# Score products by alternating row halves, one weight piece and two masks at other places, and the last sums in two parts a step

## The chip, the cores and the metric

The kernel runs on one core of one Trainium2 chip. The metric is the device time of that core in microseconds (us), the median of several executions. TensorE (PE) multiplies, VectorE (DVE), ScalarE (ACT) and GpSimd (POOL) work on rows of 128 partitions, SyncE (SP) issues most of the transfers. The engines run their own instruction streams in order and wait for one another by semaphores.

## The reference

Three stages follow one another, all in float32: a gated linear attention with a decaying state over 4 sequences of 768 tokens (8 heads of 48), a dense layer pair with the activation h·tanh(softplus(h)), and a mixture of 8 experts in which every expert gets exactly 384 of the 3072 tokens.

```python
def _attn_ref(r, k, v, w, u):            # (4, 8, 768, 48)
    for t in range(S):
        cur = einsum('bhd,bhe->bhde', u[None] * kt, vt)
        y[:, :, t] = einsum('bhd,bhde->bhe', rt, state + cur)
        state = wt[:, :, :, None] * state + einsum('bhd,bhe->bhde', kt, vt)

def _moe_ref(x, w_in, w_out):            # x (3072, 384), w_in (384, 2048)
    h = x @ w_in
    g = h * tanh(log1p(exp(h)))
    return g @ w_out

def _moe2_ref(x, w_gate, w1, w2):        # 8 experts, w1 (8, 384, 1024)
    # tokens go to experts by descending logit until an expert has 384
    out[mask] = maximum(x[mask] @ w1[e], 0) @ w2[e]
```

## The kernel before

**The tokens** are taken in 24 chunks of 128 (six to a sequence). Two chunks are a turn of the first stage; there are 12 turns (`NI`), each with 16 slots (`SLOTS`). Every engine's program runs the same loop, `first_stage`, which calls that engine's `turn(i, slot)`; so the order of the work on each engine is written out by slot. In turn i the dense layer pair works on chunks 2i and 2i+1, and the attention beside it on the chunks of the next turn, n0 = 2i+2 and n1 = 2i+3.

**On PE** slots 0 to 7 of a turn are `tile(i, j)`, 18 products each into a bank of `hb`, and slots 8 to 15 are `sums(i - 1, j)`, 12 products each, for the turn before. Between them stand the attention's steps: `scores(n0)` in slot 3, `keys(n0)` in 5, `values(n0)` in 6, `turn_x(n0)` in 7, and the same for n1 in slots 8, 9, 10 and 11. The last chunk of a sequence has no `keys` and no new state; it is n1 of turns 1, 4, 7 and 10.

**A set of score products** (`scores(n)`) is 8 products of float32, 64 rows deep: the heads' features stand in two halves of the partitions (0 to 63 and 64 to 127), four products for each, and the halves go to two banks. Each product is two passes on PE, so a set is 16 rows of the trace, with the names rdec, kdiv. Before, all four products of one half are written ahead of the four of the other. DVE's `masks(n)` multiplies the two banks with the upper triangle (`att`), and `keys(n)` waits for the first of the two.

**On DVE** a turn has, by slot: `copied` (h out of a bank, slots 0 to 7), `products`, `inverse`, `key_side`, `query_side` (the decays of the coming chunks), `masks`, `dots`, `sum_x`, `new_state`, `low_x`, and `gated` for the activation. `low_x(n1)` stands in slot 12.

**On ACT** slots 0 to 8 are tanh and arctan, slot 8 also `turn_x(n0)` (writes x_hi), the table load, eight sines and `keys(n1)`; slots 9 to 15 are `rounded` (g_hi), which waits for PE's `sums`, and `turn_x(n1)` in slot 12.

**The expert weights** are split into two float16 parts in the shadow of the first stage, in 32 pieces of 128x1536. A piece is loaded by SP into one of two stage buffers (`piece_in`), rounded by ACT (`split_out(n)[:, 0]`), its remainder is made by DVE (`expert_piece`, two slots after ACT), and it is stored by SP (`piece_out`), which is followed at once by the load of the piece after next. So the third piece of a turn is loaded once DVE has finished the first, and the fourth once DVE has finished the second. `split_turns` gives turns 2 to 7 three pieces each, turns 8, 9 and 10 four, and turn 11 two. `SPLIT_SLOTS` are ACT's slots. SP issues in a fixed order too: `pieces_of(i, ...)`, `turned` and `by_token` (the inputs of coming chunks) wait in one queue.

**The second stage** chooses tokens for the experts in rounds. In each round six steps run to and fro between PE and DVE: `counts(r, t)` (24 small products of a comparison), DVE's `full`, `maxima(r, t)` (one product), DVE's next threshold and comparison (`cmp`). In round 0, where no expert's tokens are there yet, PE does the last six groups of `sums` of turn 11 meanwhile, 12 products after each `maxima`.

Of the kernel before, what the change touches and what calls it, by code (L numbers as in the profile page):

```python
# [15 lines left out]
HP = 64  # L16
# [43 lines left out]
def moe_chain(nc, wt_d, kt_d, rt_d, r_d, k_d, v_d, u_d, win_d, wout_d, wg_d, wot_d, w1_d, w2_d, out_d):  # L60
# [4 lines left out]
    with ctx:  # L65
# [198 lines left out]
            begin = [3 * (k - 2) + max(0, k - 8) for k in (i, i + 1)]  # L264
            return range(begin[0], min(begin[1], PIECES))

        SPLIT_SLOTS = (1, 3, 5, 7)

        def split_now(i, slot):
            k = SPLIT_SLOTS.index(slot)  # L270
# [35 lines left out]
        def _(sp):  # L306
# [87 lines left out]
            for i in range(NI - 2):  # L394
                pieces_of(i, slice(0, 1))
                turned(2 * i + 5)
                pieces_of(i, slice(1, 2))
                by_token(2 * i + 4)
                pieces_of(i, slice(2, 4))
                by_token(2 * i + 5)  # L400
                if i == 1:
                    for n in range(2):
                        piece_in(n)
                if i < NI - 3:
                    turned(2 * i + 6)
# [5 lines left out]
        def _(pe):  # L411
# [3 lines left out]
            def scores(n):  # L415
                c = n % CH
                pe.wait_ge(s["kdiv"], n + 1)
                pe.wait_ge(s["rdec"], n + 1)
                if n > 1:
                    pe.wait_ge(s["ktok"], with_keys(n))  # L420
                    if first_of(n - 1):
                        pe.wait_ge(s["state"], with_keys(n))
                    else:
                        pe.wait_ge(s["snew"], sums_in(n))
                for t, dst in enumerate(score_banks(n)):
                    rows = slice(HP * t, HP * (t + 1))
                    for q in range(NQ):
                        last = mm(dst[:, q * P:(q + 1) * P], kdiv[c][rows, q, :], rdec[c][rows, q, :],
                                  start=True, stop=True)
                    last.then_inc(s["att_ps"], 1)  # L430

            def keys(n):
                if last_of(n):
# [79 lines left out]
                            last = mm((T1, Y)[c][:, 0:E], lo_, w_hi, start=False, stop=end)  # L513
                last.then_inc(s["logit"], 1)

            def sums(i, j):
                if i == 0 and j % 2 == 0:
                    pe.wait_ge(s["whi"], 4 + j // 2 + 1)
                    pe.wait_ge(s["woutlo"], j // 2 + 1)
                if j == 0 and i == 0:  # L520
                    pe.wait_ge(s["foldhi"], 1)
                    pe.wait_ge(s["foldlo"], 1)
                elif j == 0:
                    pe.wait_ge(s["L"], CH * i)
                    pe.wait_ge(s["x2a"], CH * i)
                rounded_parts(i, j)
                for c in range(CH):
                    for f in range(2):
                        t = (2 * j + f) * TOK + c * P
                        hi_, lo_ = g_hi[:, t:t + P], g_lo[:, t:t + P]  # L530
                        first, end = j == 0 and f == 0, j == NJ - 1 and f == 1
                        mm(ab[c][:, 0:DE], hi_, wout_hi[:, 2 * j + f, :], start=first, stop=False)
                        mm(ab[c][:, 0:DE], hi_, wout_lo[:, 2 * j + f, :], start=False, stop=False)
                        last = mm(ab[c][:, 0:DE], lo_, wout_hi[:, 2 * j + f, :], start=False, stop=end)
                last.then_inc(s["mm"], 1)

            def finish(i, step):
                pass
# [168 lines left out]
            for r in range(E - 1):  # L707
                for t in range(NSTEP):
                    counts(r, t)
                    units(r, ("A", t), unit)  # L710
                    maxima(r, t)
                    units(r, ("B", t), unit)
                    if r == 0:
                        sums(NI - 1, SUMS["B", t])
                ranks(r)
                units(r, ("C", 0), unit)
            ranks(E - 1)
# [184 lines left out]
        def _(dve):  # L902
# [105 lines left out]
                                       ).then_inc(s["wlo" if kind == "in" else "woutlo"], 1)  # L1008

            def expert_piece(i, slot):  # L1010
                for n in split_now(i, slot - 2):
                    dve.wait_ge(s["phi"], n + 1)
                    out = split_out(n)
                    V.scalar_tensor_tensor(out[:, 1, :], split_raw(n), (SW1, SW2)[n // 2 % 2], out[:, 0, :],
                                           ALU.mult, ALU.subtract).then_inc(s["plo"], 1)

            def turn(i, slot):
# [38 lines left out]
                if slot < NJ:  # L1056
                    if i == 1 and slot == 6:
# [1 line left out]
                        V.scalar_tensor_tensor(wout_lo[:, :, DM:DE],  # L1059
                                               ab[0][:, 0:FT * E].rearrange("p (f e) -> p f e", e=E), SW_GATE,  # L1060
                                               wout_hi[:, :, DM:DE], ALU.mult, ALU.subtract).then_inc(s["foldlo"], 1)
                    if slot == 4 and with_att:
                        masks(n0)
                    if slot == 7 and with_att:
                        sum_x(n0)
                        new_state(n0)
# [1 line left out]
                    if with_att:  # L1068
                        if slot == 0:
                            products(n1)  # L1070
                        elif slot in (1, 2):
                            inverse(n1, slot - 1)
                        elif slot == 3:
                            key_side(n1)
                        elif slot == 4:
                            query_side(n1)
                        elif slot == 5:
                            dots(n0)
# [22 lines left out]
                if i == 1 and slot == 10:  # L1101
                    split_piece(7)
                if slot == 9:
                    expert_piece(i, slot)
                    gated(i, 0)
                    gated(i, 1)
                elif slot == 10:
# [7 lines left out]
                elif slot >= 12:  # L1115
# [6 lines left out]
                    if with_next:  # L1122
# [5 lines left out]
                        else:  # L1128
                            key_side(n2)
                            query_side(n2)  # L1130

            def finish(i, step):
                pass
# [444 lines left out]
```

## Time and profile before

| | |
|---|---|
| median of 3 runs | 845.85 us (845.01 to 848.41) |
| the profiled execution | 849.38 us, its span 847.6 us |
| mean granted clock of TensorE | 0.968 |
| PE busy | 802.7 us, 95% of the span |
| DVE busy | 641.2 us, 76% |
| ACT busy | 405.4 us, 48% |
| POOL busy | 282.4 us, 33% |
| DMA | 133.48 MB, mean 157 GB/s |

The span is the profiled execution from its first to its last instruction; 1.8 us of the time lie outside it. The first stage lasts to 558 us, round 0 of the second from 564 to 588 us. A turn lasts 43 to 49 us: turn 2 begins at 120.4 us, turn 6 at 295.3, turn 8 at 382.7, turn 9 at 431.9, turn 10 at 479.6.

### The profile page before, as it was taken

What the parts mean: (1) busy time and instruction counts of PE and PEld (TensorE: products, weight loads), DVE (VectorE), ACT (ScalarE), POOL (GpSimd) and SP (SyncE); (2) the same over time, 40 slices, a digit from 0 to 9 for tenths busy, and PEclk for the clock granted to TensorE, in tenths of its full rate; (3) what the DMA queues carried; (4) which work ended last, traced back from release to release, by engine and by line L of the source; (5) the groups of instructions that cost most, each with busy time, mean ns of one, the idle gap of its engine ahead of it and who ended that gap; (6) DMA issues with size and microseconds to landing.
All of it is one profiled execution on the core that took longest, in us unless ns stands there. A gap on an engine that the chain in (4) does not pass through costs nothing. (4 is left out here: it accounts for less than half of the span.)

```text
span 847.6 us, 16953 instructions
## 1 busy us (share of the span) xinstructions
PE 802.7 (95%) x6744; PEld 596.4 (70%) x6744; DVE 641.2 (76%) x1123; ACT 405.4 (48%) x655; POOL 282.4 (33%) x244
## 2 busy tenths in 40 slices
PE   8999999999999999999898999986799999999995
PEld 8888878787878787868676777754465665666662
DVE  8879788898979897979696987767768677776220
ACT  2457557575767667575756476920112211212221
POOL 3315262534444443444251625001212312313311
PEclk9897999999999999999999999998599999999999
DMA  9952236363545445463817354103324244235410
GB/s 312 334 193 61 72 125 249 105 243 125 218 155 201 173 168 207 140 232 120 315 59 289 121 182 136 75 20 131 139 106 177 68 167 178 89 146 205 190 43 29
DMA packets 47790, 133.48 MB, mean 157 GB/s; under 512 B 5344, under 2 KB 19808, under 8 KB 45664
## 3 DMA queue, kind: packets, MB, share of 16 engines
q1 hardware_dynamic: 38880, 93.07, 31.2%
q0 software_dynamic: 5376, 34.61, 11.1%
q10 hardware_dynamic: 3456, 4.72, 1.5%
q8 instruction: 54, 0.88, 0.4%
q14 instruction: 24, 0.20, 0.1%
HBM read 97.78 MB, written 34.60 MB: 156 GB/s over the span
## 5 line engine op out<-in xcount | busy, mean ns | idle before, releaser
L413 PE MATMUL bank<-x_hi,win_hi 128*128 128x256 f16 x576 | 160.5, 279 | 0.0
L413 PE MATMUL bank<-x_lo,win_hi 128*128 128x256 f16 x576 | 160.3, 278 | 0.0
L413 PE MATMUL bank<-x_hi,win_lo 128*128 128x256 f16 x576 | 160.1, 278 | 0.0
L1438 POOL TENSOR_TENSOR g_lo<-t_sb,g_hi 128x512 f16<-128x512 f32 x88 | 117.4, 1355 | 82.0 <-ACT g_hi L726 82.0
L413 PE MATMUL bank<-wout_hi,g_hi 128*128 128x392 f16 (+1 forms) x416 | 129.5, 318 | 0.8 <-issue 0.8
L413 PE MATMUL bank<-wout_lo,g_hi 128*128 128x392 f16 (+1 forms) x416 | 129.2, 317 | 0.0
L413 PE MATMUL bank<-wout_hi,g_lo 128*128 128x392 f16 (+1 forms) x416 | 129.1, 317 | 0.0
L1422 POOL TENSOR_TENSOR dv<-v_tok,dot 128x384 f32<-128x384 f32 x24 | 39.6, 1649 | 210.3 <-DVE dot L948 210.3
L726 ACT ACTIVATE g_lo<-bank 128x384 f16<-128x384 f32 x64 | 31.4, 490 | 144.5 <-PE bank L413 144.5
L726 ACT ACTIVATE g_hi<-t_sb 128x512 f16<-128x512 f32 x96 | 56.8, 624 | 89.1 <-DVE t_sb L995 65.9
L995 DVE TENSOR_TENSOR t_sb<-t_sb,h_sb 128x512 f32<-128x512 f32 x96 | 89.8, 964 | 5.4 <-ACT t_sb L726 3.4
L726 ACT ACTIVATE t_sb<-h_sb 128x512 f32<-128x512 f32 x96 | 60.1, 626 | 64.5 <-DVE h_sb L988 64.4
L918 DVE RECIPROCAL inv<-cum 128x256 f32<-128x256 f32 x48 | 83.3, 1737 | 0.0
L988 DVE TENSOR_SCALAR h_sb<-bank 128x512 f32<-128x512 f32 x96 | 64.0, 667 | 15.9 <-PE bank L413 15.9
L726 ACT ACTIVATE t_sb<-t_sb,half 128x512 f32<-128x512 f32 x96 | 67.1, 706 | 0.0
L1309 DVE SCALAR_TENSOR_TENSOR g_lo<-bank,g_lo 128x384 f16<-128x384 f32 x64 | 35.1, 549 | 41.0 <-ACT g_lo L726 40.6
L413 PEld LDWEIGHTS bank<-x_hi,win_hi 128*128 128x128 f16 x576 | 58.3, 101 | 9.3 <-issue 0.2
L413 PEld LDWEIGHTS bank<-x_lo,win_hi 128*128 128x128 f16 x576 | 57.5, 100 | 7.9
L413 PEld LDWEIGHTS bank<-x_hi,win_lo 128*128 128x128 f16 x576 | 57.6, 100 | 7.7
L726 ACT ACTIVATE stage<-stage 128x1536 f16<-128x1536 f32 (+1 forms) x33 | 48.6, 1473 | 25.5 <-DMA stage<-in_moe_w 25.5
L726 ACT ACTIVATE t_sb<-t_sb,half_pi 128x512 f32<-128x512 f32 x96 | 60.7, 709 | 0.1
L413 PEld LDWEIGHTS bank<-wout_hi,g_lo 128*128 128x128 f16 x416 | 40.1, 98 | 26.4 <-issue 0.3
(179 smaller groups left out, 1514.0 us busy)
## 6 DMA issues: line engine op xcount, KB each, us to landing
stage<-in_moe_w SPq DMA_DIRECT2D x32, 768.0 KB, 6.7
w_split<-stage SPq DMA_DIRECT2D x32, 768.0 KB, 5.3
wt<-in_w_turned SPq DMA_DIRECT2D x24, 258.0 KB, 5.3
kt<-in_k_turned SPq DMA_DIRECT2D x24, 256.0 KB, 4.8
rt<-in_r_turned SPq DMA_DIRECT2D x24, 256.0 KB, 5.2
r_tok<-in_r SPq DMA_DIRECT2D x24, 192.0 KB, 6.5
k_tok<-in_k SPq DMA_DIRECT2D x24, 192.0 KB, 6.8
v_tok<-in_v SPq DMA_DIRECT2D x24, 192.0 KB, 4.8
```

Of the source, the lines that this page charges most:

```text
L413: return nc.tensor.matmul(*a, **k)
L726: return nc.scalar.activation(out, in_, f, **k)
L918: V.reciprocal(inv[:, qs, :], cum[n % CH][:, qs, 1:PW]).then_inc(s["inv"], 1)
L988: V.tensor_scalar(h_sb[:, j * GW:(j + 1) * GW], hb[HB[j]][:, :], 0.5, None, ALU.mult).then_inc(s["hcp"], 1)
L995: V.tensor_tensor(t, t, h_sb[:, j * GW:(j + 1) * GW], ALU.mult).then_inc(s["g"], 1)
L1309: V.scalar_tensor_tensor(h_lo[f % 3][:, :], bank[3 + f % 3][:, 0:CAP], 0.0, h_hi[f % 3][:, :], ALU.max, ALU.subtract).then_inc(s["hlo"], 1)
L1422: G.tensor_tensor(dv[:, :, :], v_tok[c][:, :, :], dot[:, :].rearrange("p (h o) -> p h o", o=1).to_broadcast([P, H, D]), ALU.mult).then_inc ...
L1438: G.tensor_tensor(g_lo[:, j * GW:(j + 1) * GW], t_sb[:, j * GW:(j + 1) * GW], g_hi[:, j * GW:(j + 1) * GW], ALU.subtract).then_inc(s["glo" ...
```

## The change

Four edits. The score products of the two row halves alternate, one of each half in turn, for every chunk. The fourth piece of a turn (turns 8, 9 and 10) moves on ACT from slot 7 to slot 12, on DVE from slot 9 to the end of slot 14, and on SP behind the inputs of chunk 2i+5. `masks(n0)` moves on DVE from the start of slot 4 to slot 3, and so ahead of the remainder of the turn's first piece. In round 0 three of the twelve products of `sums` stand ahead of `maxima` and nine behind it.

```diff
-        SPLIT_SLOTS = (1, 3, 5, 7)
+        SPLIT_SLOTS = (1, 3, 5, 12)
...
                 by_token(2 * i + 4)
-                pieces_of(i, slice(2, 4))
+                pieces_of(i, slice(2, 3))
                 by_token(2 * i + 5)
+                pieces_of(i, slice(3, 4))
...
-                for t, dst in enumerate(score_banks(n)):
-                    rows = slice(HP * t, HP * (t + 1))
-                    for q in range(NQ):
+                for q in range(NQ):
+                    for t, dst in enumerate(score_banks(n)):
+                        rows = slice(HP * t, HP * (t + 1))
                         last = mm(dst[:, q * P:(q + 1) * P], kdiv[c][rows, q, :], rdec[c][rows, q, :],
                                   start=True, stop=True)
-                    last.then_inc(s["att_ps"], 1)
+                        if q == NQ - 1:
+                            last.then_inc(s["att_ps"], 1)
...
-            def sums(i, j):
+            def sums(i, j, part=slice(0, None)):
...
+                for c, g, w, start, stop in ops[part]:
+                    last = mm(ab[c][:, 0:DE], g, w, start=start, stop=stop)
+                if part.stop is None:
+                    last.then_inc(s["mm"], 1)
...
                     units(r, ("A", t), unit)
+                    if r == 0:
+                        sums(NI - 1, SUMS["B", t], slice(0, 3))
                     maxima(r, t)
                     units(r, ("B", t), unit)
                     if r == 0:
-                        sums(NI - 1, SUMS["B", t])
+                        sums(NI - 1, SUMS["B", t], slice(3, None))
...
             def expert_piece(i, slot):
+                if slot - 2 not in SPLIT_SLOTS:
+                    return
...
-                    if slot == 4 and with_att:
-                        masks(n0)
...
                         elif slot == 3:
                             key_side(n1)
+                            masks(n0)
...
                 if slot == 9:
-                    expert_piece(i, slot)
                     gated(i, 0)
...
                             key_side(n2)
                             query_side(n2)
+                    expert_piece(i, slot)
```

On PE, `scores(n)` for an even chunk; bank6 takes the half of partitions 0 to 63, bank5 the other. Before:

```order
L413 MATMUL bank6<-rdec0,kdiv0 128x128 x4
L413 MATMUL bank5<-rdec0,kdiv0 128x128 x4
```

and now:

```order
L414 MATMUL bank6<-rdec0,kdiv0 128x128
L414 MATMUL bank5<-rdec0,kdiv0 128x128
L414 MATMUL bank6<-rdec0,kdiv0 128x128
L414 MATMUL bank5<-rdec0,kdiv0 128x128
L414 MATMUL bank6<-rdec0,kdiv0 128x128
L414 MATMUL bank5<-rdec0,kdiv0 128x128
L414 MATMUL bank6<-rdec0,kdiv0 128x128
L414 MATMUL bank5<-rdec0,kdiv0 128x128
```

The same eight products stand in another order, and both halves are now complete at the end of the set.

On DVE, slots 3 and 4 of a turn from 2 on; the row with stage2 is the remainder of the first piece, the two with att are the masks. Before:

```order
L988 TENSOR_SCALAR h_sb<-bank2 128x512
L926 TENSOR_TENSOR kdiv1<-kt1,inv 128x512
L1014 SCALAR_TENSOR_TENSOR stage2<-stage0,stage2 128x1536
L941 TENSOR_TENSOR att<-bank6,upper 128x4x128
L941 TENSOR_TENSOR att<-bank5,upper 128x4x128
L988 TENSOR_SCALAR h_sb<-bank3 128x512
```

and now:

```order
L995 TENSOR_SCALAR h_sb<-bank2 128x512
L933 TENSOR_TENSOR kdiv1<-kt1,inv 128x512
L948 TENSOR_TENSOR att<-bank6,upper 128x4x128
L948 TENSOR_TENSOR att<-bank5,upper 128x4x128
L1023 SCALAR_TENSOR_TENSOR stage2<-stage0,stage2 128x1536
```

Both masks have passed the piece; what stands behind them is as before.

On ACT, turn 8 from slot 7 to slot 12; stage3<-stage1 is the fourth piece. Before:

```order
L726 ACTIVATE stage3<-stage1 128x1536
L726 ACTIVATE t_sb<-t_sb,half 128x512
L726 ACTIVATE x_hi1<-bank7 128x3x128
L807 ACT_TABLE_LOAD
L726 ACTIVATE t_sb<-t_sb,half_pi 128x512 x5
```

and now it stands behind the second x_hi of the turn:

```order
L822 ACT_TABLE_LOAD
L733 ACTIVATE g_hi<-t_sb 128x512 x4
L733 ACTIVATE x_hi1<-bank7 128x3x128
L733 ACTIVATE stage3<-stage1 128x1536
L733 ACTIVATE g_hi<-t_sb 128x512 x4
```

The piece has moved past the last arctan, both x_hi, both table loads, the sines and four g_hi.

## Rows read from the trace of the kernel before

**Rows 1.** Waits: who waited for whom: us in total, times, longest us.

```profile
ACT stage L726 <- DMA stage<-in_moe_w: 25.5, 12, 3.5
...
PE bank L437 <- DVE att L941: 12.3, 11, 3.7
```

**Rows 2.** Timeline of turn 6, DVE, PE, SP's queue and ACT; [idle before <-releaser].

```profile
307.27 1.75 DVE L1014 SCALAR_TENSOR_TENSOR stage<-stage 128x1536 f16<-128x1536 f32 x1
308.94 0.68 DVE L941 TENSOR_TENSOR att<-bank,upper 128x512 f32<-128x512 f32 x1
...
309.67 0.33 PE L437 MATMUL bank<-ident,kdiv 128*128 128x128 f32 x1 [0.68 <-DVE att L941]
...
309.61 0.61 SPq L376 DMA_DIRECT2D stage<-in_moe_w  x1
...
315.94 1.48 ACT L726 ACTIVATE stage<-stage 128x1536 f16<-128x1536 f32 x1 [2.17 <-DMA stage<-in_moe_w]
...
332.45 0.47 ACT L726 ACTIVATE x_hi<-bank 128x384 f16<-128x384 f32 x1
```

**Rows 3.** Timeline of ACT, the g_hi ahead of x_hi(n1), turns 2 to 7.

```profile
156.15 0.63 ACT L726 ACTIVATE g_hi<-t_sb 128x512 f16<-128x512 f32 x1 [0.81 <-PE bank L413]
...
200.69 0.63 ACT L726 ACTIVATE g_hi<-t_sb 128x512 f16<-128x512 f32 x1 [1.33 <-PE bank L413]
...
243.49 0.63 ACT L726 ACTIVATE g_hi<-t_sb 128x512 f16<-128x512 f32 x1 [0.44 <-PE bank L413]
...
287.26 0.63 ACT L726 ACTIVATE g_hi<-t_sb 128x512 f16<-128x512 f32 x1 [0.69 <-PE bank L413]
...
331.91 0.63 ACT L726 ACTIVATE g_hi<-t_sb 128x512 f16<-128x512 f32 x1 [1.33 <-PE bank L413]
...
374.71 0.63 ACT L726 ACTIVATE g_hi<-t_sb 128x512 f16<-128x512 f32 x1 [0.45 <-PE bank L413]
```

**Rows 4.** Timeline (start us, us, instruction) around one set of scores, turn 10.

```profile
487.33 0.27 PE L413 MATMUL bank<-x_hi,win_lo 128*128 128x256 f16 x1
487.54 1.71 PE L413 MATMUL bank<-rdec,kdiv 64*128 64x128 f32 x16
...
488.53 0.72 PE L413 MATMUL bank<-rdec,kdiv 64*128 64x128 f32 x5
489.18 0.28 PE L413 MATMUL bank<-x_hi,win_hi 128*128 128x256 f16 x1
```

**Rows 5.** Score products in flight (x) in two stretches of 0.02 us, same set.

```profile
487.95:487.97 0.02, 0.02 (x2) 1.00 0.00 0
488.50:488.52 0.02, 0.02 (x4) 1.00 0.00 0
```

**Rows 6.** Timeline of ACT, turns 8 and 9: third piece, fourth piece, x_hi(n1).

```profile
403.44 1.48 ACT L726 ACTIVATE stage<-stage 128x1536 f16<-128x1536 f32 x1 [2.21 <-DMA stage<-in_moe_w]
...
410.42 1.48 ACT L726 ACTIVATE stage<-stage 128x1536 f16<-128x1536 f32 x1 [3.24 <-DMA stage<-in_moe_w]
...
424.40 0.47 ACT L726 ACTIVATE x_hi<-bank 128x384 f16<-128x384 f32 x1
...
451.77 1.48 ACT L726 ACTIVATE stage<-stage 128x1536 f16<-128x1536 f32 x1 [1.78 <-DMA stage<-in_moe_w]
...
472.25 0.47 ACT L726 ACTIVATE x_hi<-bank 128x384 f16<-128x384 f32 x1
```

**Rows 7.** Timeline of PE, two steps of round 0 and one of round 1.

```profile
567.71 0.76 PE L413 MATMUL bank<-oh,cmp 128*32 128x8 bf16 x24
568.78 0.17 PE L413 MATMUL bank<-full,rest_b 32*128 32x8 bf16 x1 [0.32 <-DVE full L1219]
...
570.99 0.76 PE L413 MATMUL bank<-oh,cmp 128*32 128x8 bf16 x24
...
599.09 0.18 PE L413 MATMUL bank<-full,rest_b 32*128 32x8 bf16 x1 [0.32 <-DVE full L1219]
...
600.81 0.35 PE L413 MATMUL bank<-oh,cmp 128*32 128x8 bf16 x7 [1.54 <-DVE cmp L1209]
```

More of the change, by code:

```diff
@@ L526, in sums @@
                 rounded_parts(i, j)
+                ops = []
                 for c in range(CH):
@@ L530, in sums @@
                         hi_, lo_ = g_hi[:, t:t + P], g_lo[:, t:t + P]
+                        w_hi, w_lo = wout_hi[:, 2 * j + f, :], wout_lo[:, 2 * j + f, :]
                         first, end = j == 0 and f == 0, j == NJ - 1 and f == 1
[L532 to L535, printed above, removed]
+                        ops += [(c, hi_, w_hi, first, False), (c, hi_, w_lo, False, False), (c, lo_, w_hi, False, end)]
+                for c, g, w, start, stop in ops[part]:
+                    last = mm(ab[c][:, 0:DE], g, w, start=start, stop=stop)
+                if part.stop is None:
+                    last.then_inc(s["mm"], 1)
             def finish(i, step):
```

## The prediction

> **What bounds the kernel now.** The first view is the page's busy time, in the table: PE 95% of the span, DVE 76%, ACT 48%. The list of waits comes next. PE waited for DVE's masks ahead of `keys` 11 times, 12.3 us in all, 3.7 us at the longest [rows 1]: two long ones in turns 8 and 9 (`keys(n1)`), nine short ones in turns 2 to 10 (`keys(n0)`), like the 0.68 us of turn 6 [rows 2]. ACT waited 12 times for the load of a piece, 25.5 us in all [rows 1]. That looks harmless, as ACT is half idle; the timeline of one turn shows that it isn't.
>
> Turn 6 [rows 2] is to be read as a ring. DVE has no idle time from `low_x(n1)` of one turn to the masks of the next, so the end of the first piece's remainder (307.27 plus 1.67, where the masks start) is fixed by when `low_x(n1)` began. SP then stores that piece and issues the load of the third at 309.61; ACT gets it at 315.94, after 2.17 us of waiting. From there ACT has no idle time until the g_hi ahead of x_hi(n1), where it waits 1.33 us for PE [rows 3]; x_hi(n1) starts at 332.45, and `low_x(n1)` waits for it. ACT's part of the ring is 332.45 - 315.94 - 1.33 = 15.18 us. So beside PE a second ring (DVE, SP and DMA, ACT) closes in each turn, and its slack against PE is that wait: 0.81, 1.33, 0.44, 0.69, 1.33 and 0.45 us in turns 2 to 7 [rows 3], 5.05 us in six turns.
>
> **Alternating halves.** A set takes 1.64 us on PE, from 487.54 to 489.18 [rows 4]; the other 23 are built alike. In the middle of the first half two products are in flight, where the second half begins four [rows 5]: for some passes both halves run side by side. One half alone issues a pass every 0.112 us (five passes in 0.72 us, the last 0.27 long [rows 4]). Of the 1.64 us, 15 steps from first to last pass take 1.44; if the halves always overlap, only the 8 passes of one half remain, the first 0.21 as now (an estimate from the start of rows 4), six of 0.112 behind it: 0.88 us. That is 0.55 us less, a set of about 1.09. If passes may only start in the written order, the second pass of a product overlaps the first of the next alone, and 0.33 us is saved. Nothing in the rows excludes a loss, if a change of half costs something (below). I take 0.55, since in rows 5 the overlap is full while it lasts. The Trainium skill (TensorEngine Tiling (Array Packing), Key Properties) says that different tiles can execute weight loads and matmuls in parallel, up to 2x for a contraction of 64 or less. The four in flight agree; by its factor a set would fall to 0.82 us, an estimate from that page.
>
> Six sets come before turn 2, worth 6 x 0.55 = 3.3 us. Those of the prologue and of chunk 3 stand where PE waits for DVE anyway, and one at a slower clock gives more; I take 2.1 us, between 1 and 3.3. In turns 2 to 9 the sets shorten PE's ring only. In turn 10 the set of chunk 23 counts, 0.55 us.
>
> **Masks ahead of the first piece.** This removes 1.67 us from the way to `keys(n0)` and with it the short waits. But the piece now ends two masks later, 2 x 0.60 = 1.20 us (0.68 long each [rows 2], of which the next instruction covers 0.08), and behind it on SP's queue stand its store, the load of the third piece and `turned(2i+5)`. The load is issued at 310.8 in place of 309.61, and ACT, which already waits for it, gets it 1.20 us later. Nothing hides that: ACT stays busy up to x_hi(n1). In turns 2 to 7 the second ring grows by 1.20 us less its slack: 6 x 1.20 - 5.05 = **+2.15 us**. PE, which could do a turn 1.1 (two sets) plus 0.2 to 0.7 us faster, gets new waits at `keys(n1)`, since x_hi(n0), `low_x(n0)` and `masks(n1)` follow the third piece; in turn 6 I expect about 1.0 us there. The bounds for the shift of the load are 0 (it was late for another reason) and 1.7 us (it meets the inputs' transfers).
>
> **The fourth piece.** In turns 8 and 9 ACT waited 3.24 us and about as long for the fourth piece ahead of x_hi(n0) [rows 6]; that is what held PE up for 3.7 and 3.2 us [rows 1]. Moved behind x_hi(n1), its load is long there. Turn 8: third piece at 403.44 + 1.20, plus 15.18, gives x_hi(n1) at 419.82 in place of 424.40 [rows 6]: **-4.58 us**. But DVE's part now stands at the end of slot 14, in the stream without idle time: 1.67 us more ahead of the next turn's `copied`, masks and first piece. Turn 9: 451.77 + 1.20 + 1.67 + 15.18 = 469.82 in place of 472.25: **-2.43 us**. In turn 10 the 1.67 us cancels against the masks' at `keys(n0)`, and no `keys(n1)` follows; -0.55 as above. ACT's 1.4 us in slot 12 lie in its waits for `gated`; the store and the second load in SP's queue have over 6 us until the next turn needs them.
>
> **Sums in two parts.** A step of round 0 lasts 570.99 - 567.71 = 3.28 us [rows 7]. PE's 24 small products are issued in 0.6 us, then it waits for DVE's `full` until 568.78. Three products of 0.167 us with two changes of shape at about 0.10 (0.21 against 0.11 us at the start of rows 4) put `maxima` at 569.02, 0.24 us later. In round 1, with nothing between, the next counts follow `maxima` by 1.72 us [rows 7]; PE with nine products needs as much. So the counts come at 570.74, 0.25 us earlier. Four such steps give 1.0, the first, where DVE is late with its grids, 0.5, the last costs 0.24: **-1.3 us**, with 0.5 and 2 as bounds. Round 0 leads straight to the first gather of rows, so this counts.
>
> **Sum** against the profiled execution: 849.4 - 2.1 + 2.15 - 4.58 - 2.43 - 0.55 - 1.3 = 840.6 us. The median was 3.5 us below that execution: 845.85 - 8.8 = **837.0 us**.
>
> **Rivals.** (A) The forecast, own range 833 to 841. Chance 0.60.
>
> (B) PE alone bounds the first stage: the second ring doesn't tighten, since the third load doesn't shift with the piece. Then all 24 sets count, 13.2 us; of the 12.3 us of waits 9.0 (the piece in the next turn's stream takes 2 x 1.67 back), about 1 us of slower clock behind the longest wait, and 1.3 in round 0: 24.5 us, 821 us. For it: PE's 95%. Against it: no idle time on ACT from the third piece to the g_hi, six times. Chance 0.15.
>
> (C) Slower: each change of half costs as the change of shape does at the start of a set, 0.10 us [rows 4]. Seven changes add 0.7 us, 24 sets 16.8 us, against 11.3 for waits, clock and round 0: 851.4 us. It decides from 0.07 us a change on. Against it: in rows 5 the halves mix freely. The same page of the Trainium skill says that changing the tiling mode, not just the tile, drains the array; by that rule alternating tiles is free and this rival falls. Chance 0.06.
>
> (D) The second ring grows by more: the third load, now beside `turned` and the inputs, comes 1.7 instead of 1.2 us later in eight turns, 4 us more: 841 us, to 845 if the fourth piece's load is also late. Chance 0.14. The change may also do less than it says, if PE takes the products in order: 0.22 us less for some five sets, 1 us, inside A. The remaining 0.05 are spread.
>
> **How the numbers follow.** The predicted time is A's. The range 826 to 843 holds A, most of D, the part of B in which the ring tightens a little, and leaves out B's far end, C and the tail of D. About 0.5% (4.2 us) is what can be told from no change here: A, B and most of D's near half are faster (0.83), the rest of D is the same (0.11), C is slower (0.06).
>
> **What would show it.** A set of 1.1 us (not 0.8, 1.3 or 1.6); ACT's third piece in turns 2 to 10 with a wait of about 3.4 instead of 2.2 us; the wait for PE at the g_hi ahead of x_hi(n1) near zero; no wait at `keys(n0)` in turns 2 to 8 but about 1 us at `keys(n1)` in turns 2, 3, 5, 6, 8 and 9; turns 4 and 7 longer than before by 0.75 us, turn 8 shorter by 4.6; steps of round 0 at 3.0 us. Waits of ACT for the load unchanged and turns shorter by 1 us or more would make B right and this prediction wrong.

## The result and the profile after

The changed kernel takes 843.62 us (median of 17 runs, 840.11 to 846.74) against 847.03 us (842.92 to 849.3) for the kernel before in the same comparison: a ratio of 0.9963, 95% interval 0.995 to 0.9976. It is faster by 3.4 us. The forecast was 8.8 us faster, 837.0 us, with a range of 826 to 843 us. The profiled execution took 845.52 us, its span is 843.8 us.

The first rows of the page, with the chain that ended last:

```profile
span 843.8 us, 16959 instructions
...
PE 787.3 (93%) x6744; PEld 577.0 (68%) x6744; DVE 649.3 (77%) x1123; ACT 403.4 (48%) x655; POOL 284.9 (34%) x244
...
PE 35%; DVE 31%; issue 13%; ACT 12%; DMA 6%; POOL 1%; SPq 1%; DVEq 0%; ACTq 0%; POOLq 0%
PE bank L414 34%; DVE inv L925 7%; ACT t_sb L733 6%; DMA stage<-in_moe_w 5%; DVE cum L916 4%; DVE h_sb L995 3%; DVE t_sb L1002 3%; DVE stage L1023 2%; DVE kdiv L933 2%; DVE att L948 2%; ACT g_hi L733 2%; ACT L814 1%; PE bank L664 1%; DVE rdec L940 1%; ACT L822 1%
```

A kernel in which PE is busy for 93% of the span now has a chain that lies on DVE, ACT and a DMA for half of the time. (The shares of the chain on the page of before add up to 39% alone, since it could be followed back only to 513 us; so the two chains can't be set side by side.) The chain itself, between the first piece of turn 6 and x_hi(n1) of the same turn (chain of waits, in order of time: start us, us, what):

```profile
308.66 0.45 DVE att L948
309.11 0.07 issue
309.18 0.67 DVE att L948
309.86 1.68 DVE stage L1023
311.53 0.01 issue
311.55 0.52 SPq L380
312.07 0.04 issue
312.12 6.34 DMA stage<-in_moe_w
318.46 0.02 issue
318.48 0.02 ACT stage L733
...
332.91 0.61 ACT g_hi L733
333.52 0.38 ACT x_hi L733
333.91 0.02 issue
333.93 0.03 DVE x_lo L988
```

That is the second ring of the prediction, a chain of waits that closes once a turn: two masks, the piece, its store, the load of the third piece, ACT up to x_hi(n1), `low_x(n1)`. No PE stands in it. The waits of ACT and PE in turns 2 to 10 (who waited for whom: us, times, longest us), which answer to [rows 1] and [rows 3]:

```profile
ACT stage L733 <- DMA stage<-in_moe_w: 30.6, 9, 3.6
ACT g_hi L733 <- PE bank L414: 0.3, 1, 0.3
```

```profile
PE bank L414 <- ACT ktok L733: 7.9, 9, 1.5
PE bank L439 <- DVE att L948: 6.5, 13, 0.8
PE bank L414 <- DVE h_sb L995: 6.1, 4, 1.8
```

ACT waits 3.4 us a turn for the third piece instead of 2.2, and its wait for PE ahead of x_hi(n1) is gone but for 0.3 us. PE's wait at `keys` fell from 12.3 to 6.5 us, but it waits 14.0 us for `ktok` and `h_sb`, which the list of before did not have in this place: the ring holds PE up where it can.

The set of scores, and one step of round 0 (timeline of PE: start us, us, instruction), which answer to [rows 4] and [rows 7]:

```profile
303.84 1.16 PE L414 MATMUL bank<-rdec,kdiv 64*128 64x128 f32 x16
304.93 0.28 PE L414 MATMUL bank<-x_hi,win_hi 128*128 128x256 f16 x1
...
564.80 0.76 PE L414 MATMUL bank<-oh,cmp 128*32 128x8 bf16 x24
...
566.09 0.17 PE L414 MATMUL bank<-full,rest_b 32*128 32x8 bf16 x1
...
567.80 0.76 PE L414 MATMUL bank<-oh,cmp 128*32 128x8 bf16 x24
```

A set takes 304.93 - 303.84 = 1.09 us, 1.64 before. A step takes 3.00 us, 3.28 before, and PE no longer waits ahead of `maxima`.

Where the time went. A turn is measured here from the start of the preceding turn's `low_x(n1)` (the second `x_lo` of a turn on DVE's timeline) to its own. The third row is the kernel of a run below in which only the last sums are changed; it does the same as the kernel before up to the second stage, and so is a second execution of it here. Us:

| | up to turn 2 | turns 2 to 7 | turn 8 | turn 9 | turn 10 | first piece ends, turn 6 |
|---|---|---|---|---|---|---|
| before | 113.4 | 262.35 | 49.15 | 47.85 | 45.67 | 20.70 |
| after | 109.6 | 268.85 | 44.99 | 46.59 | 45.59 | 22.47 |
| only the sums changed | 108.7 | 262.04 | 50.40 | 48.55 | 44.53 | 20.45 |
| difference, after less before | -3.8 | +6.5 | -4.2 | -1.3 | -0.1 | +1.77 |

With 1.0 us less behind that, this is the 3.8 us between the spans. The last column is the end of the first piece on DVE, counted from the start of `low_x(n1)`. The first and the third row differ by 0.3 us in turns 2 to 7 together, but by 4.7 us up to turn 2 and by 0.7 to 1.3 us in each of turns 8, 9 and 10, with the same work. So two single executions can be compared in turns 2 to 7; a difference of about 1 us in turn 8, 9 or 10 tells nothing.

### The profile page after: what moved, and what is told of

It reads as the page before. It is cut to its first block, busy times and chain, and to the rows that moved or that the text cites. A ratio compares the mean times of both kernels' runs of the same rounds, so it can differ in the third digit from the quotient of the medians.

```text
span 843.8 us, 16959 instructions
## 1 busy us (share of the span) xinstructions
PE 787.3 (93%) x6744; PEld 577.0 (68%) x6744; DVE 649.3 (77%) x1123; ACT 403.4 (48%) x655; POOL 284.9 (34%) x244
## 4 chain that ended last, share of the span: by engine, by line
PE 35%; DVE 31%; issue 13%; ACT 12%; DMA 6%; POOL 1%; SPq 1%; DVEq 0%; ACTq 0%; POOLq 0%
PE bank L414 34%; DVE inv L925 7%; ACT t_sb L733 6%; DMA stage<-in_moe_w 5%; DVE cum L916 4%; DVE h_sb L995 3%; DVE t_sb L1002 3%; DVE stage L1023 2%; DVE kdiv L933 2%; DVE att L948 2%; ACT g_hi L733 2%; ACT L814 1%; PE bank L664 1%; DVE rdec L940 1%; ACT L822 1%
## 5 line engine op out<-in xcount | busy, mean ns | idle before, releaser
L1446 POOL TENSOR_TENSOR g_lo<-t_sb,g_hi 128x512 f16<-128x512 f32 x88 | 119.8, 1384 | 87.8 <-ACT g_hi L733 87.8
L1002 DVE TENSOR_TENSOR t_sb<-t_sb,h_sb 128x512 f32<-128x512 f32 x96 | 93.4, 1001 | 6.3 <-ACT t_sb L733 4.2
L733 ACT ACTIVATE stage<-stage 128x1536 f16<-128x1536 f32 (+1 forms) x33 | 48.6, 1472 | 30.6 <-DMA stage<-in_moe_w 30.6
L1023 DVE SCALAR_TENSOR_TENSOR stage<-stage 128x1536 f16<-128x1536 f32 x32 | 57.4, 1793 | 5.1 <-ACT stage L733 5.0
```

Source lines behind the costliest of these rows:

```text
L733: return nc.scalar.activation(out, in_, f, **k)
L1002: V.tensor_tensor(t, t, h_sb[:, j * GW:(j + 1) * GW], ALU.mult).then_inc(s["g"], 1)
L1446: G.tensor_tensor(g_lo[:, j * GW:(j + 1) * GW], t_sb[:, j * GW:(j + 1) * GW], g_hi[:, j * GW:(j + 1) * GW], ALU.subtract).then_inc(s["glo" ...
```

## The experiments

Each was timed beside runs of the kernel before on its own chip. The ratios are to those, with their 95% intervals, and it is the ratios that are compared where two kernels did not run together.

### Each part alone

Masks back in slot 4, all else as in the changed kernel:

```diff
-                            masks(n0)
+                    if slot == 4 and with_att:
+                        masks(n0)
```

> The changed kernel with its masks(n0) put back to slot 4, behind the first piece's remainder; the other three edits stay. Ring theory (DVE's stream, the third piece's load, ACT up to x_hi(n1)): the piece is finished 1.20 us earlier in each of turns 2 to 10, ACT's wait for the third load falls from 3.4 to about 2.2 us, turns 2 to 7 fall from about 44.6-45.4 us to about 43.3 us each, and the whole is 8 to 10 us faster than the changed kernel, about 1.3% faster than the kernel before. Rival (PE bounds the first stage and the masks' place saves its waits): PE waits 0.2 to 1.2 us at keys(n0) again in nine turns, and the whole is 3 to 5 us slower than the changed kernel, so about equal to the kernel before.

Measured: 840.41 us, ratio 0.9885 (0.9859 to 0.9911). The masks' place costs the changed kernel 0.8%, 6.6 us, less than the 8 to 10 expected. ACT's waits for the third piece fall to 1.8 to 2.4 us. Turns 2 to 7 fall back to 262.0 us in all, as in the kernel before, but not to the expected 43.3 us each: PE now waits 16.1 us at `keys`, in 12 waits.

The kernel before with the alternating order alone:

```diff
-                for t, dst in enumerate(score_banks(n)):
-                    for q in range(NQ):
+                for q in range(NQ):
+                    for t, dst in enumerate(score_banks(n)):
```

> The kernel before with the alternating row halves alone. Sets of 1.09 us. Ring theory: turns 2 to 7 lose at most their slack of 0.44 to 1.33 us; PE's way to the masks stays bound by DVE, so only the set of chunk n1 counts, about 0.5 us a turn; with 3 to 4 us ahead of turn 2 and nothing in turns 8 and 9 (the fourth piece's load holds them) it is 6 to 7 us faster than before, ratio 0.992. Rival (PE bounds everything): 24 sets times 0.55 is 13 us, ratio 0.984. If masks and weights wait for the later completion of the first half: no gain.

Measured: 846.21 us, 0.9979 (0.9962 to 0.9996). Less than expected: turns 2 to 7 take 261.8 us, 0.5 less than before, though each holds two sets that are 0.55 us shorter. The first piece ended later in the turns that could gain (21.2 to 21.3 us behind `low_x(n1)` in turns 2, 3 and 5, before 20.6 to 20.7). Turns 8 and 9, with the fourth piece in its old place, took 50.1 and 50.0 us, against 49.2 and 47.9 in one execution of the old order and 50.4 and 48.6 in the other. The list of waits of PE shows where the saving went:

```profile
PE bank L438 <- DVE att L942: 23.1, 14, 4.4
```

It was 12.3 us before. At `keys(n0)` PE waited 1.1 to 1.8 us in each of turns 2 to 7, before 0.2 to 0.7: PE arrives earlier and DVE's masks do not. What PE saves, DVE's stream takes back.

The kernel before with masks(n0) ahead of the piece alone (the opposite of the first diff):

> The kernel before with masks(n0) alone moved ahead of the first piece's remainder. Ring theory: ACT's wait for the third load grows by 1.2 us in turns 2 to 10; turns 2 to 7 are 0 to 2 us longer, turns 8 and 9, where the fourth load follows the second piece and not the first, about the same: the whole 3 to 6 us slower than before, ratio 1.004 to 1.007. Rival: the nine short waits at keys(n0), 5.4 us, go, ratio 0.994.

Measured: 856.59 us, 1.0089 (1.0071 to 1.0106). Slower, as the ring says, and more than the expected 3 to 6 us. Turns 2 to 7 take 269.3 us. Turn 9, for which no change was expected, takes 51.7 us (47.9 and 48.6 in the two executions of the old order).

The kernel before with the fourth piece in slot 12 alone:

```diff
-            SPLIT_SLOTS = (1, 3, 5, 7)
+            SPLIT_SLOTS = (1, 3, 5, 12)
```

(with DVE's part at the end of slot 14 and SP's store behind `by_token(2i+5)`, as in the change)

> The kernel before with the fourth piece alone moved to slot 12 on ACT and slot 14 on DVE. Theory: the waits of 3.7 and 3.2 us at keys(n1) in turns 8 and 9 go, turn 8 falls from 49.2 to about 44.6 us; the piece's 1.7 us in DVE's stream take back that much in turn 9 and in turn 10: 849.4 less 4.5, less 1.5, plus 0.5, so 5 to 6 us faster than before, ratio 0.993 to 0.994. Rival (the piece only moves the wait, to tile(3) and keys(n0) of the next turn, in full): ratio 0.998 or more.

Measured: 840.6 us, 0.9901 (0.9882 to 0.992). This is more than the expected 5 to 6 us. Turn 8 takes 43.9, turn 9 46.3, turn 10 44.5 us, together 8.0 us less than in the execution of before and 8.8 less than in the second one. This part alone gives more than twice what the whole change gives.

The kernel before with the last sums in two parts alone:

```diff
+                    if r == 0:
+                        sums(NI - 1, SUMS["B", t], slice(0, 3))
                     maxima(r, t)
                     units(r, ("B", t), unit)
                     if r == 0:
-                        sums(NI - 1, SUMS["B", t])
+                        sums(NI - 1, SUMS["B", t], slice(3, None))
```

> The kernel before with the last sums in two parts a step alone. My sum for this edit was -1.3 us (ratio 0.9985): 16 steps of round 0, of which those whose middle wait was for the maxima get shorter. From the trace of the changed kernel, from the anchor of the last turn to the end about 1.0 us shorter. Theory: 0.997 to 1.0. Rival (the two-part order costs by switching between operand types): over 1.002.

Measured: 846.53 against 847.07 us, 0.9989 (0.9975 to 1.0004): a gain of the expected size that cannot be told from none. (The anchor in the expectation is the start of `low_x(n1)`.)

The product of the four ratios is 0.9979 x 1.0089 x 0.9901 x 0.9989 = 0.9957, and the whole change measures 0.9963. Within the intervals the parts add up.

### The stretch of DVE that grew by more than the masks

The masks put 1.20 us on the way to the first piece, yet its end moved by 1.77 us in turn 6. The first instructions of that stretch on DVE, and POOL beside them (timelines: start us, us, instruction, idle before). Of the kernel before:

```profile
288.31 0.56 DVE L981 SCALAR_TENSOR_TENSOR x_lo<-bank,x_hi 128x384 f16<-128x384 f32 x1
288.79 1.06 DVE L995 TENSOR_TENSOR t_sb<-t_sb,h_sb 128x512 f32<-128x512 f32 x1
289.77 2.18 DVE L909 TENSOR_TENSOR_SCAN cum<-wt,heads 128x516 f32<-128x516 f32 x1
...
285.68 7.22 POOL L1438 TENSOR_TENSOR g_lo<-t_sb,g_hi 128x512 f16<-128x512 f32 x5 [3.76 <-ACT g_hi L726]
```

Of the changed kernel:

```profile
289.05 0.56 DVE L988 SCALAR_TENSOR_TENSOR x_lo<-bank,x_hi 128x384 f16<-128x384 f32 x1 [1.76 <-ACT x_hi L733]
289.52 1.63 DVE L1002 TENSOR_TENSOR t_sb<-t_sb,h_sb 128x512 f32<-128x512 f32 x1
291.08 2.18 DVE L916 TENSOR_TENSOR_SCAN cum<-wt,heads 128x516 f32<-128x516 f32 x1
293.18 1.57 DVE L1002 TENSOR_TENSOR t_sb<-t_sb,h_sb 128x512 f32<-128x512 f32 x1
...
287.23 6.98 POOL L1446 TENSOR_TENSOR g_lo<-t_sb,g_hi 128x512 f16<-128x512 f32 x5 [3.77 <-ACT g_hi L733]
```

In both, POOL makes five g_lo remainders in one burst, and the operations of DVE beside it are long. Before, `low_x(n1)` began 2.63 us after the burst had begun, now 1.82 us, since the wait of ACT for PE between g_hi and x_hi(n1) [rows 3] has gone: DVE meets more of the burst, and its t_sb product takes 0.57 us more. The theory: the slack of the ring had let POOL's burst pass, and closing it brings the burst back. The test holds POOL's remainders from the third of a turn on until DVE has made products(n2):

```diff
                 pool.wait_ge(s["ghi"], NJ * i + j + 1)
+                if j == 2 and 1 <= i < NI - 2:
+                    pool.wait_ge(s["cum"], CH * (i + 1) + 3)
```

> The changed kernel, with POOL's third and later remainders g_lo of a turn held back until DVE has done the scan (products) of slot 12. Theory: in the changed kernel x_hi(n1) follows g_hi with no wait for PE, so DVE's gated(4) (0.60 to 1.56 us) and scan (1.14 to 2.10 us) run while POOL writes g_lo, and that is what made DVE's stream to the first piece 0.6 to 1.0 us longer than the masks alone explain. With the hold the gated falls towards 0.6 and the scan to 1.1-1.2, the end of the first piece from 22.5 to about 20.7 us after low_x(n1), and the kernel is 5 to 12 us faster than the changed one. Rival (the longer stream has another cause, or the clash only moves to the next gated): unchanged within 2 us.

Measured: 836.0 against 845.9 us, 0.9871 (0.985 to 0.9892). Beside the changed kernel's 0.9963 that is 0.9% faster. Its rows at the start of turn 6:

```profile
287.57 0.68 DVE L1002 TENSOR_TENSOR t_sb<-t_sb,h_sb 128x512 f32<-128x512 f32 x1
288.17 1.23 DVE L916 TENSOR_TENSOR_SCAN cum<-wt,heads 128x516 f32<-128x516 f32 x1
289.31 0.67 DVE L1002 TENSOR_TENSOR t_sb<-t_sb,h_sb 128x512 f32<-128x512 f32 x1
289.90 1.75 DVE L925 RECIPROCAL inv<-cum 128x256 f32<-128x256 f32 x1
...
295.25 1.64 DVE L933 TENSOR_TENSOR kdiv<-kt,inv 128x512 f32<-128x512 f32 x1
...
289.57 8.34 POOL L1448 TENSOR_TENSOR g_lo<-t_sb,g_hi 128x512 f16<-128x512 f32 x6 [2.74 <-DVE cum L916]
```

The three operations behind `low_x(n1)` fall from 1.63 to 0.68, from 2.18 to 1.23 and from 1.57 to 0.67 us. The burst now meets `kdiv` and `rdec` instead, 0.68 to 1.64 us each, while the two reciprocals between keep their 1.75 us. The first piece ends 0.73 us earlier (21.74 in turn 6), turns 2 to 7 take 265.3 us. The expectation had put its end at about 20.7: a part of the clash only moved, as its rival said.

That the closed slack is what brings the burst back can be read turn by turn. How long ACT waits for PE ahead of x_hi(n1) varies from turn to turn and from kernel to kernel, and in turns 3 to 8 the end of the first piece follows the wait in the turn before. Of the kernels with the masks behind the piece, in us:

| ACT's wait for PE ahead of x_hi(n1) | none | 0.43 to 0.69 | 0.78 to 0.86 | 0.95 to 0.98 | 1.33 |
|---|---|---|---|---|---|
| first piece ends, no hold | 21.28 (once 21.16) | 20.7 | 20.6 | 20.4 | 20.2 |
| first piece ends, with the hold | 20.55 | (at 0.38) 20.55 | 20.55 | | |

The upper row is from the kernel before and from those with the masks back, the alternating order, the fourth piece or the sums alone. The lower row is from the two runs below that have the hold and the masks behind the piece. With the masks ahead of the piece the figures are 1.20 us higher: 22.48 behind no wait, 21.61 behind a wait of 1.00, 21.75 with the hold. So closing the slack costs DVE 0.6 to 1.05 us a turn, and with the burst held it costs nothing.

The hold with the masks back in slot 4:

> The masks back in slot 4 (as in e1) with POOL's remainders held. In e1 a turn is DVE's stream up to the masks, then PE; so what the hold takes from the stream, 0.6 to 1.9 us a turn, comes off the turn as long as the load's slack allows (0.8 to 1.3 us): 4 to 9 us faster than e1. Rival: PE or the load already bound e1, same as e1 within 2 us.

Measured: 833.15 us, 0.984 (0.9815 to 0.9865). Turns 2 to 7 take 259.2 us, 9.7 less than in the changed kernel; the masks back took off 6.9 alone and the hold 3.6 alone. Both causes are there, and in these turns they nearly add. In the ratios they give 1.2% together and 0.8% and 0.9% singly; the intervals leave open how much of that difference is noise.

### Cutting the ring by a later third piece

If the ring runs through the load of the third piece, that piece can be moved to where its load is long there. ACT takes it in slot 9 and DVE in slot 11, ahead of sum_x(n1):

```diff
-        SPLIT_SLOTS = (1, 3, 5, 12)
+        SPLIT_SLOTS = (1, 3, 9, 12)
                 elif slot == 11 and 1 <= i < NI - 1:
+                    expert_piece(i, slot)
                     sum_x(n1)
```

> The changed kernel with the third piece of a turn moved too, on ACT from slot 5 to 9, on DVE from 7 to 11. Ring theory: ACT no longer waits for a load ahead of x_hi(n0), the second ring opens, a turn falls from 44.6-44.9 us to about 43, and the whole is 12 to 20 us faster than the changed kernel, ratio to before 0.973 to 0.982. Rival (the ring is DVE's stream and PE, the load has no part in it): within 3 us of the changed kernel.

Measured: 857.56 us, 1.0127 (1.0105 to 1.0149). Wrong sign. ACT's waits for the load were gone as meant, and DVE and PE had new ones (timeline of turn 6, and the list of waits of PE):

```profile
291.61 1.76 DVE L1023 SCALAR_TENSOR_TENSOR stage<-stage 128x1536 f16<-128x1536 f32 x1 [4.48 <-ACT stage L733]
```

```profile
PE bank L469 <- DVE x_tok L962: 22.4, 9, 3.4
```

DVE stands 4.48 us at the piece, with sum_x(n1) behind it, and PE waits for `x_tok` in nine turns. The same with the hold of POOL:

> Both: third piece later and POOL's remainders held. If DVE's stream to the masks still bounds after the ring is open, 3 to 10 us faster than the third piece later alone; if PE bounds by then, the same within 2 us.

Measured: 855.8 us, 1.0101 (1.0077 to 1.0125). The wait for `x_tok` was 22.0 us here, so the hold had little to give.

The obvious repair is DVE's part behind `low_x(n1)` and its gated product, in slot 12:

```diff
                     gated(i, slot - 8)
+                    if slot == 12:
+                        expert_piece(i, 11)
```

> The changed kernel, with the third piece of a turn rounded by ACT behind its first rounding of g_hi (as in the run in which this made the kernel 1.3% slower), but its half on DVE behind low_x(n1) and the gated product behind that, no longer ahead of sum_x(n1). In the slower run DVE waited 4.0 and 4.5 us in turns 5 and 6 for ACT's half of the third piece, with sum_x(n1) behind it, and PE then waited for x_tok 9 times, 22.4 us in all. Theory (that wait alone made it slower; the load of the third piece was long off the path): the x_tok wait goes to near zero, the ring through the third piece's load is cut, ACT waits no more for it (30.6 us in the changed kernel), turns 2 to 7 fall from the changed kernel's 44.8 us to 42.5 to 43.8, and the time is 828 to 838 us, a ratio to the kernel before of 0.977 to 0.99. Rival (moving the piece costs by its load on the rings of the queues or by ACT's order, wherever DVE takes it): 850 us or more, ratio over 1.0. Second rival (ring cut, but ACT's 1.2 us piece ahead of the x_hi(n1) copy delays x_hi(n1) as much as the load did): within 0.5% of the changed kernel, ratio 0.991 to 1.0.

Measured: 850.62 against 847.07 us, 1.0052 (1.0031 to 1.0073). Wrong again, on the rival's side. The wait for `x_tok` is gone, but there is a third ring. The chain of waits from `low_x(n1)` of turn 8 to x_hi(n1) of turn 9:

```profile
427.23 1.04 DVE t_sb L1002
428.27 2.63 DVE stage L1023
430.90 2.10 DVE cum L916
...
441.48 0.61 DVE h_sb L995
...
442.14 10.09 PE bank L414 x70
...
452.66 7.49 PE bank L414 x68
...
460.18 0.70 DVE h_sb L995
...
471.88 1.37 ACT stage L733
...
474.81 0.38 ACT x_hi L733
```

The piece lies on DVE between `low_x(n1)` and the copy of slot 0, which frees a bank for PE, and on ACT between its last sines and x_hi(n1). There it costs 2.63 + 1.37 = 4.0 us a turn, on a ring that runs through PE. (The piece alone takes 1.67 us on DVE; beside POOL's burst, 2.63.) PE waited 16.3 us for `h_sb`, 7.6 in the changed kernel.

The same with the hold, and then with masks(n0) in slot 4 as well:

> As the run before it in this set (third piece late on ACT, behind low_x(n1) on DVE), and POOL holds the remainders from the third of a turn until products(n2) are done, as in the run of 836 us. If the DVE stream to the first piece no longer lies on any ring, since the load of the third piece has 20 us more, the hold brings little: within 0.5% of the run without it. If the stream on DVE still sets the length of a turn by another way (keys side to products to scores), it brings 0.5 to 1%.

> As the run before it, with masks(n0) back in slot 4. With the ring through the third load in place, masks(n0) in slot 3 cost 0.8%. If that cost was the ring alone, then with the third piece late the place of masks(n0) decides only PE's wait ahead of keys(n0), 0.3 to 1.9 us a turn, and this one is 0 to 1% slower than the one with masks in slot 3. If it is faster by 0.5% or more, the masks in slot 3 cost by something else than the ring.

Measured: 847.31 us, 1.0005 (0.9986 to 1.0024), 0.5% better than without the hold. That lies on the line between the two readings of the expectation and decides neither: DVE's part of the piece ends 1.3 us earlier, yet turns 3 to 7 are only 0.2 us shorter each. The other: 856.84 us, 1.0107 (1.009 to 1.0124). With the ring through the load cut, masks in slot 4 are 1.0% slower than in slot 3, and PE's wait at `keys` is 17.2 us instead of 2.2. So early masks pay here, and what they cost in the changed kernel comes by their place ahead of the piece. Cutting the ring this way did not pay at either of the two places tried, as each lies on another ring.

### Masks early, but out of the ring

That suggests one swap: the masks stay in slot 3, behind the piece and ahead of the copy of slot 4.

```diff
                             key_side(n1)
+                            expert_piece(i, slot)
                             masks(n0)
```

(with `split_piece(4)`, a piece of other weights, ahead of it in turn 1, where it stood)

> The changed kernel with one pair swapped on DVE in slot 3: the half of the turn's first piece goes ahead of masks(n0), the masks stay ahead of the copy of slot 4. Theory (masks(n0) cost only by lying ahead of the piece, on the ring of piece, store, load, third piece on ACT, x_hi(n1), low_x(n1)): the end of the first piece falls by 1.2 us to 21.3, turns 2 to 7 from 44.8 to about 43.7 as with the masks back in slot 4, time 836 to 842 us, ratio 0.986 to 0.993. Rival (the masks cost by lying ahead of the copy of slot 4 and all that DVE does behind it, or by being early): within 0.3% of the changed kernel, ratio 0.993 to 1.0.

> As the run before it, and POOL holds the remainders from the third of a turn until products(n2). The hold was worth 0.7 to 0.9% in both versions that kept the ring (9.9 us of 845.9, 7.3 of 840.4) and 0.4% where the ring was cut. By the theory this one has the shortest stream to the first piece of all with early masks: 828 to 836 us, ratio 0.978 to 0.987, the same as the fastest kernel so far (833.2) within 0.4%. By the rival it equals the changed kernel with the hold, 836 us.

Measured: 838.71 against 846.58 us, 0.991 (0.9881 to 0.994), and with the hold 832.12 us, 0.9839 (0.9812 to 0.9866). Both within what the ring says; in the first of them the first piece ends at 21.1 to 21.3 us in turns 2, 3, 5 and 6. The worth of the hold, which the second expectation puts at 0.7 to 0.9% for both earlier kernels, is by the ratios 0.9% with the masks early, 0.5% with the masks back and 0.7% here; the 9.9 us named there are the gain against the kernel before. The chain of the first of the two between 300 and 330 us, a stretch of turn 6, by line:

```profile
by line: PE bank L414 67.3%; issue 10.2%; DVE inv L925 5.5%; PE bank L439 3.6%; DVE t_sb L1002 3.4%; DVE stage L1023 2.6%; DVE h_sb L995 2.3%; DVE att L948 2.3%; DVE kdiv L933 2.2%; ACT x_hi L733 1.6%; PE bank L469 1.1%; ACT g_hi L733 0.1%;
```

The load is off the chain and PE back on it. The last kernel is level with the one with the masks in slot 4 and the hold (0.984), and the first with the one with the masks in slot 4 (0.9885): once the masks stand behind the piece, slot 3 gives nothing over slot 4.

Lengths in us, measured as above, and the ratio:

| kernel | turns 2 to 7 | turn 8 | turn 9 | turn 10 | ratio |
|---|---|---|---|---|---|
| changed | 268.9 | 45.0 | 46.6 | 45.6 | 0.9963 |
| masks in slot 4 | 262.0 | 43.8 | 47.2 | 46.0 | 0.9885 |
| piece ahead of masks | 262.2 | 43.8 | 45.6 | 46.0 | 0.991 |
| changed, hold | 265.3 | 44.7 | 45.6 | 44.2 | 0.9871 |
| masks in slot 4, hold | 259.2 | 43.1 | 44.8 | 43.4 | 0.984 |
| piece ahead of masks, hold | 259.2 | 43.1 | 44.8 | 45.1 | 0.9839 |

## Why the prediction was wrong, point by point

The sign was right, the gain was 3.4 instead of 8.8 us. The measured parts beside the forecast's (us, each part alone from its ratio, with the interval):

| part | forecast | measured |
|---|---|---|
| alternating halves | -2.65 | -1.8 (-3.2 to -0.3) |
| masks ahead of the piece | +2.15, and 1.20 in each of turns 8 and 9: +4.55 | +7.5 (6.0 to 9.0) |
| fourth piece | -7.01 with those 2.4: -9.4 | -8.4 (-10.0 to -6.8) |
| sums in two parts | -1.3 | -0.9 (-2.1 to +0.3) |

**Alternating halves.** The 1.09 us of a set was met to the hundredth. The 2.1 us at the start can't be judged by the profile. The trace shows 3.8 us, but the kernel with only the sums changed, which is the kernel before up to there, reached turn 2 at 108.7 us, 4.7 us ahead of before's 113.4. The granted clock differs (windows: stretch, us, PE busy, clock, DMA share, GB/s), of that kernel:

```profile
0.00:50.00 50.00, 46.52 (x375) 0.97 0.92 325
50.00:113.00 63.00, 61.45 (x488) 0.95 0.31 97
```

In the profiled execution of before these two stretches had 0.90 and 0.89, in that of the changed kernel 1.00 and 0.95. So the sum against one profiled execution carried some 4 us that belong to that execution. I had taken it off only as a whole, by the median. Of turn 10's 0.55 us the traces of before and after show 0.08; but turn 10 took 45.67 and 44.53 us in the two executions of the old order, so this term can't be judged either. The interval of this part alone (-3.2 to -0.3) holds the forecast.

**Masks ahead of the first piece: the step that failed.** The prediction put 6 x 1.20 - 5.05 = +2.15 us on turns 2 to 7; they grew by 6.5 us. The mechanism is the one forecast, and the chain, ACT's 3.4 us and the closed wait for PE show it; its size was wrong in three terms. The end of the first piece moved by 11.5 us in six turns instead of 7.2, since DVE's operations behind `low_x(n1)` grew too; the way from there to ACT's third piece by 1.6 us instead of none (6.8 to 7.2 us, before 6.6 to 6.9); ACT's part up to x_hi(n1) gave back 6.5 us instead of 5.05. That makes 11.5 + 1.6 - 6.5 = 6.6. The first of the three is the large one. I counted the slack, ACT's wait for PE [rows 3], as a reserve without a use. Something ran in it: POOL's burst, which slows DVE. The table of waits and ends above shows it: a closed slack costs DVE's stream 0.6 to 1.05 us, and nothing with the burst held. The third term comes in part from a misreading: ACT had no idle time up to the g_hi in four turns, not in six. In turns 4 and 7 it waited 0.33 and 0.39 us for DVE's `h_sb` on the way, so the ring had 0.7 us more slack than the 5.05. Why the load itself took 0.3 us more was not tried; the inputs' transfers behind it on SP's queue are a guess.

**The fourth piece.** Turn 8: -4.16 for -4.58 us. Turn 9: -1.26 for -2.43. Against the second execution of the old order they are -5.4 and -2.0, so the sizes are met as far as single traces can tell. In turn 9 the first piece ended 3.83 us later than before (24.16 for 20.33 us), where 1.20 + 1.67 = 2.87 had been counted, and the third load came 0.5 us later still.

**Sums in two parts.** A step of 3.00 us, as forecast, and 1.0 us less behind the first stage for 1.3. Single traces differ there by as much: 1.5 us less with this part alone, 0.8 us more in the kernel with the masks back, which has it too.

**The signs named ahead.** Seen: the set of 1.1 us, ACT's wait of 3.4 us, the wait for PE near zero, steps of 3.0 us. PE's wait at `keys(n1)` was 0.57 to 0.82 us for about 1.0, in five of the six turns named (none in turn 2). Not seen: no wait at `keys(n0)` (0.28 to 0.42 us stayed in most turns, so the masks still come late there); turns 4 and 7 longer by 0.75 us (by 1.85 and 1.70). DVE's streams of these two turns start behind the two longest waits for PE, 1.33 us each in turns 3 and 6 [rows 3], and grew the most, by 2.25 us.

**The rivals.** B, PE alone, fell, by the chain. C, a cost of each change of half, fell, by the 1.09 us. D, the second ring growing by more, had 0.14 and the time 841 to 845, where the result lies. Its price was right and its reason only partly: 1.6 us of it came by the load, and more than twice as much (11.5 - 7.2 = 4.3 us) by DVE's stream. That the result lies in D's range is so in part by luck.

## What to carry to other kernels

A wait that looks like slack on a ring may be what lets another engine's burst go by; before it is spent, look at which engines run beside the stretch that would move into it. Work that is moved "off" a path in a kernel with in-order engines lands on another one: follow each of its instructions (here ACT's and DVE's part of a piece, 1.4 and 1.7 us) to what is queued behind it on that engine, since two such moves that looked free made the changed kernel 0.9 and 1.6% slower (1.0052 and 1.0127 beside its 0.9963). And where a change has parts, time each alone: here one part was worth more than all four. And two executions of the same code can differ by more than the term that is looked for (here 4.7 us up to turn 2, about 1 us in turn 9): find a stretch where they agree before one trace is taken from another.

## What the runs showed of the hardware

DVE's operations with two inputs in SBUF grew by up to 0.96 us beside POOL's remainders, whatever their own length: `t_sb` 0.60 to 1.56, `cum` 1.14 to 2.10, `kdiv` 0.60 to 1.56, the piece's remainder 1.67 to 2.63 us (next start less start; the durations of the rows are 0.08 longer). A reciprocal with one input kept its 1.66 us, a copy from PSUM its 0.60. POOL suffers too: five remainders in 6.98 us are 1.40 each, and one alone takes 1.15 us:

```profile
295.56 1.15 POOL L1446 TENSOR_TENSOR g_lo<-t_sb,g_hi 128x512 f16<-128x512 f32 x1 [1.35 <-ACT g_hi L733]
```

The Trainium skill (SBUF — State Buffer, SBUF: two separate sides) says that DVE and GpSimd share a pair of ports under an exclusive lock, held for a whole instruction, and that DVE contends for it with two SBUF inputs. The rows agree: an operation that has to stand behind one of POOL's pays nearly its 1.15 us, not a share of its own length.

The alternating order gave the whole overlap that the rows of before let one expect: 0.55 us of a set of 1.64, with no cost to be seen at the changes of half. And the granted clock of the first 50 us lay between 0.90 and 1.00 from one profiled execution to the next; two with the same code up to there, before and the one with only the sums changed, had 0.90 and 0.97.
